# A small constant in the softmax sums: added by a two-operand operation instead of a tensor-scalar one

### What is the reference?

```python
scores = np.where(mask, scale * q @ k.T + bias, -1e9)      # 4 x 8 heads, 576 x 576, window 128
attn = np.exp(scores - scores.max(-1))
attn = attn / (attn.sum(-1) + 1e-9)
x = attn @ v
h = x @ w_in; solu = h * softmax(h)                        # 512 -> 1024
x = layer_norm(solu) * g_ln @ w_out                        # 1024 -> 512
out = (silu(x @ w_gate) * (x @ w_val)) @ w_out2            # 512 -> 1536 -> 512
```

### What was edited?

The addition of 1e-9 is written with `tensor_tensor` and reads the constant from a new last column of the constants, repeated over the four sums. VectorE's wait for the constants moves ahead of the first addition. The room for the constants grows by 32 bytes per partition, which moves the tiles placed behind it.

```diff
--- before.py
+++ after.py
@@ -77,7 +77,8 @@
 POOL_GAINS = (5,)
 ACT_GAINS = tuple(n for n in range(CM, 8) if n not in POOL_GAINS)
 C_GAIN = C_POWER + 1
-C_COLS = C_GAIN + C1
+C_TINY = C_GAIN + C1
+C_COLS = C_TINY + 1
 
 
 def wait(eng, semaphore, value):
@@ -104,7 +105,7 @@
 
         ATT, HID, OUT1 = 0, 53248, 102400
         CONST = OUT1 + 65536
-        SMALL = CONST + 3136
+        SMALL = CONST + 3168
         X2OUT = SMALL + 1024
         W_AT0 = X2OUT + 4576
         W_AT1 = W_AT0 + 15360
@@ -235,6 +236,7 @@
         own_q = const[:, C_OWNQ:C_OWNQ + P].bitcast(I32).rearrange("p (a k) -> p a k", a=1)
         first_own_q = early[0][:, E_MASK:E_MASK + 1, :].bitcast(I32)
         gain = const[:, C_GAIN:C_GAIN + C1]
+        tiny = const[:, C_TINY:C_TINY + 1]
         own_k = const[:, C_OWNK:C_OWNK + P].rearrange("p (a k) -> p a k", a=1)
         prev_k = const[:, C_PREVK:C_PREVK + P].rearrange("p (a k) -> p a k", a=1)
         key_rows = const[HD:P, C_KEYS:C_KEYS + 2 * P].rearrange("p (a k) -> p a k", a=1)
@@ -1149,7 +1151,7 @@
             def invert_sums(t, g):
                 u = 2 * t + g
                 dve.wait_ge(exp_done, u + 1)
-                nc.vector.tensor_scalar_add(pden[:, g, :], psumrow[:, g, :], 1e-9).then_inc(den_ready, 1)
+                nc.vector.tensor_tensor(pden[:, g, :], psumrow[:, g, :], tiny.to_broadcast([P, 4]), ALU.add).then_inc(den_ready, 1)
                 dve.wait_ge(den_ready, u + 1)
                 nc.vector.reciprocal(pinv[:, g, :], pden[:, g, :]).then_inc(inv_ready, 1)
 
@@ -1330,10 +1332,10 @@
                 find_max(0, 0)
                 select_own(0, 1, 0)
                 find_max(0, 1)
+                dve.wait_ge(const_in, 16)
                 invert_sums(0, 0)
                 scale_first_probs(0)
                 invert_sums(0, 1)
-                dve.wait_ge(const_in, 16)
                 unfold(0, 0)
                 scale_first_probs(1)
                 select_own(1, 0, 1)
@@ -1674,6 +1676,7 @@
             keys[2 + 2 * slot + half, slot] = k // HD == half
     c[HD:P, C_KEYS:C_KEYS + 2 * P] = keys.reshape(HD, 2 * P)
     c[:, C_POWER] = -0.5
+    c[:, C_TINY] = 1e-9
     return c
```

### What does the profiler show before the change?

One profiled execution on the slowest core, in us unless ns is written; L12 is line 12 of the kernel. 1 busy time (PEld: TensorE's weight loads), 2 busy tenths in 40 slices (PEclk: granted clock), 3 DMA queues, 4 the chain that ended last, 5 costly groups with the idle time before them and its releaser, 6 DMA issues.

```text
span 718.2 us, 12862 instructions
## 1 busy us (share of the span) xinstructions
PE 710.8 (99%) x4718; PEld 681.9 (95%) x4718; DVE 480.0 (67%) x848; ACT 410.8 (57%) x841; POOL 392.8 (55%) x400
## 2 busy tenths in 40 slices
PE   8999999999999999999999999999999999999998
PEld 7779999999999999999999999999999999999998
DVE  5987777767777777746976555555545699754650
ACT  6897777677776776664634343344433487245340
POOL 3785454544455455894839958769576947300000
PEclk9999999999999999999999999999999999999999
DMA  8834443443333323134224433414336765896822
GB/s 322 289 104 161 161 150 118 134 135 130 118 119 117 117 73 118 39 109 137 91 90 136 154 108 106 150 63 155 107 107 241 254 223 206 309 337 203 277 70 88
DMA packets 49207, 109.99 MB, mean 153 GB/s; under 512 B 3840, under 2 KB 30208, under 8 KB 49152
## 3 DMA queue, kind: packets, MB, share of 16 engines
q1 hardware_dynamic: 49152, 109.27, 44.2%
HBM read 75.04 MB, written 34.21 MB: 152 GB/s over the span
## 4 chain that ended last, share of the span: by engine, by line
PE 90%; POOL 4%; DMA 3%; DVE 1%; SPq 0%; issue 0%; ACT 0%; POOLq 0%
PE banks L648 30%; PE banks L809 18%; PE banks L634 15%; PE banks L607 14%; PE banks L593 4%; PE banks L620 2%; PE banks L578 2%; PE banks L569 2%; PE banks L570 2%; POOL w_lo L1573 2%; DMA w_raw<-in_wb 1%; POOL w_raw L1546 1%; PE banks L550 1%; DMA early<-in_early 1%; DMA early<-in_first 1%; POOL st_even L1585 1%
## 5 line engine op out<-in xcount | busy, mean ns | idle before, releaser
L648 PE MATMUL banks<-xs_hi,w_hi 128*128 128x384 f32 x504 | 169.6, 336 | 0.2 <-ACT g_sum L827 0.2
L648 PE MATMUL banks<-xs_hi,w_lo 128*128 128x384 f32 x504 | 169.3, 336 | 0.0
L648 PE MATMUL banks<-xs_lo,w_hi 128*128 128x384 f32 x504 | 169.1, 336 | 0.0
L648 PEld LDWEIGHTS banks<-xs_hi,w_hi 128*128 128x128 f32 x504 | 94.7, 188 | 1.0 <-ACT g_sum L827 0.5
L648 PEld LDWEIGHTS banks<-xs_lo,w_hi 128*128 128x128 f32 x504 | 94.7, 188 | 0.0
L648 PEld LDWEIGHTS banks<-xs_hi,w_lo 128*128 128x128 f32 x504 | 94.7, 188 | 0.0
L634 PE MATMUL banks<-lnt_hi,wout_hi 128*128 128x256 f32 (+1 forms) x288 | 85.5, 297 | 0.0
L809 PE MATMUL banks<-lot_hi,wo_hi 128*128 128x384 f32 x252 | 84.7, 336 | 0.0
L809 PE MATMUL banks<-lot_hi,wo_lo 128*128 128x384 f32 x252 | 84.5, 335 | 0.0
L809 PE MATMUL banks<-lot_lo,wo_hi 128*128 128x384 f32 x252 | 84.4, 335 | 0.0
L827 ACT ACTIVATE g_sum<-banks 128x384 f32<-128x384 f32 x84 | 41.1, 490 | 72.4 <-PE banks L648 56.6
(11 more groups left out here) (111 smaller groups left out, 1740.2 us busy)
## 6 DMA issues: line engine op xcount, KB each, us to landing
lot_raw<-unit_scratch SPq DMA_DIRECT2D x63, 384.0 KB, 4.7
qk_raw<-in_qk SPq DMA_DIRECT2D x28, 768.0 KB, 4.2
unit_scratch<-st_sums SPq DMA_DIRECT2D x18, 576.0 KB, 4.6
unit_scratch<-st_even SPq DMA_DIRECT2D x18, 384.0 KB, 2.5
unit_scratch<-st_odd SPq DMA_DIRECT2D x18, 384.0 KB, 3.2
w_raw<-in_wb SPq DMA_DIRECT2D x12, 512.0 KB, 4.3
v<-in_v SPq DMA_DIRECT2D x18, 256.0 KB, 2.7
x_scratch<-x_out SPq DMA_DIRECT2D x18, 256.0 KB, 2.7
```

The lines of the kernel that those rows point to most:

```text
L648: last = mm(ps[n % 2], w_of[l][:, k * P:(k + 1) * P], x_of[r][:, k * HALF:(k + 1) * HALF], start=start and k == 0 and i == 0, stop=k == 1 ...
```

### How fast was the old version?

| | |
|---|---|
| time, median of 3 runs | 720.95 us (720.25 to 721.52) |
| the profiled execution, span | 718.2 us |
| PE busy | 710.8 us (99%), granted clock 1.000 |
| DVE (VectorE) busy | 480.0 us (67%) |
| ACT (ScalarE) busy | 410.8 us (57%) |
| POOL (GpSimd) busy | 392.8 us (55%) |
| chain that ended last | PE 90%, POOL 4%, DMA 3%, DVE 1% |

### What was expected?

The last stages were taken as bound by TensorE, busy 99% of the span. At most 0.7 us more VectorE time, nearly all hidden, no escape and a free wait summed to 0.0 us: 720.8 us, range 719.4 to 722.0.

### Faster or slower?

Run time stayed within half a per cent, up by 0.19%.

The changed kernel takes 721.84 us (median; 721.17 to 722.87) against 720.64 us for the kernel before in the same comparison. The ratio is 1.0019 with a 95% interval of 1.0013 to 1.0025, so the kernel is slower by 1.2 us: little, but clear of the noise.

What follows compares the result with a forecast made beforehand.

Steps and rivals of the forecast that it cites:

- the bound of 0.2%: Split of the forecast's chances for the whole kernel: faster by over 0.2% 0.14, within 0.2% 0.76, slower by over 0.2% 0.10.
- the hold by GpSimd: Near 16 to 18 us, VectorE's addition waits until GpSimd's subtractions end; escaping this would save about 1.43 us of VectorE time.
- the one long addition: Old addition from 16.33 to 17.92 us, 1.59 us long; the two-operand form was expected to be held in the same way.
- The moved wait: VectorE's wait for the constants, ahead of the first addition; claimed to cost nothing, as they land some microseconds before.
- The strongest rival of the forecast: New addition escapes GpSimd, TensorE's 1.00 us gap closes, later waits shrink: 719.3 us; faster by over 0.2% had chance 0.14.
- the gap of TensorE at 18 us: TensorE idle from 17.81 to 18.81 us, before its work on the part of xt; at most 1.00 us to win back.

### Why was the prediction wrong?

**The forecast.** It said no change, 720.8 us. The kernel became slower by 1.2 us, ratio 1.0019 with an interval of 1.0013 to 1.0025. The measured 721.84 us lies inside the range of 719.4 to 722.0, and below the bound of 0.2%, but the direction is real and was not forecast. That it lies inside the range is luck: no term of the sum made the kernel longer.

**The main cause.** The change made the room for the constants 32 bytes larger, and so moved two of the three buffers from which TensorE reads the weights of the second layer. These weights are read in 12 chunks of 126 matmuls, in turn from the three buffers. In the chunks whose weights lie in these two buffers one matmul follows another after 176.5 to 176.7 ns instead of 173.3 to 173.5; in the chunks of the third buffer it is 173.5 still. Where six matmuls of a slow chunk stand in the midst of a fast one, just the steps to these six are slow (1.06 us for six, 1.04 us for the six before and the six behind). With the 32 bytes alone added to the kernel before, it took 721.70 us against 720.17 (ratio 1.0021). With only the first two weight buffers moved by 32 bytes (and the two sum tiles behind them, which TensorE does not read) it took 722.17 us against 720.11 (1.0032). With the new addition, its constant and its wait, but no tile moved, it took 720.03 us against 720.17 (0.9997). Moved by 64 bytes in place of 32, the steps were 173.3 to 173.7 ns again.

**The step that failed.** The prediction held that the change can touch the end only where the addition lies directly before something that TensorE waits for, and its sum had terms for instructions and waits alone. It counted the growth of the constants as one more column to load, and gave the moved tiles no term, although the description of the change names them. The argument that nothing of the change can reach the end while TensorE is busy works for VectorE's work. It does not work for the tiles that TensorE itself reads: where TensorE is busy, a longer step from matmul to matmul goes on to the end. The term put at nothing measured 1.5 us in the kernel with the 32 bytes alone (721.70 against 720.17 us).

**The size.** Five chunks lie in the two moved buffers and do not alternate with others (3, 4, 6, 7 and 9). An estimate from the steps is 5 x 126 x 3.2 ns, or 2.0 us. The measured stretch grew by 1.81 us in the profiles, from 256.13 to 257.94. Added up from start to start, chunks 3, 6, 7 and 9 took 0.40 to 0.42 us longer each, and chunk 10, also of a moved buffer, 0.37 us. Chunk 4 took 0.03 us less, since the kernel before waited there: two of its steps took 492 and 281 ns. By line, the waits of the second layer's matmuls in the kernel before:

```profile
its engine sat idle before it (us, times) until:
  ACT g_sum L827: 0.6, 2
  DVE xs_lo L1231: 0.3, 1
  DVE v_sum L1269: 0.2, 1
```

After the change that list is empty, which fits a slower TensorE that no longer overtakes the engines that feed it. And the output product, the matmuls behind the second layer, gave back 130.73 - 130.26 = 0.47 us. That leaves 1.34 us, near the 1.2 us of the times. With the weight buffers alone moved it stayed at 130.73 us, and that kernel has the larger ratio, 1.0032; the intervals overlap (1.0020 to 1.0044 and 1.0013 to 1.0025), so the giving back is shown by the traces and not by the times.

**What was right.** The two-operand addition did not escape the hold by GpSimd: the one long addition lasted 1.67 us, and ended at 18.31 us, 0.02 us after GpSimd's subtractions. The reason given was that VectorE's subtraction with two SBUF inputs, begun beside a GpSimd instruction, had taken 1.71 us against 1.21 for its twin; in the changed kernel the two take 1.71 and 1.21 us again. The old addition, which has one SBUF input, was held too (1.59 us), so the second input changes nothing here. The moved wait cost nothing that can be measured: with the addition and the wait, but no tile moved, the ratio was 0.9997 (0.9988 to 1.0006). The strongest rival of the forecast, an escape that closes the gap of TensorE at 18 us, did not happen; in the changed kernel's profile the gap is 1.28 us, against 0.99 before. These 0.3 us do not show in the times: with the addition but no tile moved the median did not rise.

**A small miss.** The new addition was put at 0 to 20 ns more each. Its median is 154 ns against 162, so 8 ns less; 36 of them come to 0.3 us, of no weight beside a busy TensorE.

**What stays open.** Why the place counts was not found. The first two weight buffers are slow at a multiple of 64 bytes (176.0 to 176.7 ns, at two such places) and fast 32 bytes past one (173.3 to 173.7, at two such places), but the third is fast at a multiple of 64 in every kernel but one. In that one, where it was moved by 64 bytes and the first two by 96, chunk 8 took 174.9 ns and chunk 5 took 173.8. With the second buffer alone moved its chunks took 174.7 ns and not 176.7. So more than the address of the weights being read goes into it, and the place within 64 bytes describes these runs in part and is no rule. Whether the place of the inputs counts, which TensorE reads at the same time, was not tried. The Trainium skill, page "SBUF — State Buffer", section "Operand start alignment", asks that an operand start at a multiple of its element size, and says that this is about legality and not speed: every place tried here meets that, and they differ by 3 ns in 173. The same page's section "Who interferes with whom" says that TensorE never waits on another engine. By that the longer step would not come from another engine's work; no run here tests this.

### What carries over to other kernels?

When a change shifts the layout, even by 32 bytes for one new column, measure the layout and the new instruction apart: the old layout with the new instruction takes one run, and here it showed no cost of the instruction, and the padding cost 0.2%. Where a matrix engine is busy 99% of the time, compare its step from matmul to matmul, chunk by chunk and buffer by buffer, before looking for waits. Check first whether the new data fit into the room already there: here 3112 bytes fitted into 3136, and that kernel ran in the time of before (0.9997).

### What did the runs show of the hardware?

- The step between matmuls of 384 columns in full precision changes with where the weight tiles lie in SBUF: 173.3 ns or 176.7 ns on average over whole blocks of 42 matmuls, and 174.7 or 176.0 ns in two other layouts. The granted clock is 1.000 over the second layer in both traces, the 2.4 GHz level, at which the 3.3 ns between them are 8 clocks.
- The starts of the matmuls show it; their lengths hardly do. The median length of such a matmul went from 336 to 338 ns, and that of its weight loads from 188 to 187 ns.
- A VectorE addition of 4 elements per partition with a second SBUF operand takes 154 ns where the tensor-scalar form takes 162, and the one addition of each form that met a GpSimd subtraction under way ended within 0.03 us of it (1.67 and 1.59 us long).
